# Output tiles of an attention and gated MLP kernel turned by VectorE's block transposes instead of TensorE's

## The diff under test

The output leaves `ps_out` by VectorE's block transpose, which turns each block of 32 partitions by 32 elements in its place. VectorE reads the two banks of `ps_out` with one such instruction each and writes `stage`. The copies to `out_t`, `turn_out` and the copies from `ps_aux` go. The buffer `out_t` and five semaphores go as well, and one, `staged`, is new. TensorE's first projection of the next tile now waits for `staged`.

After block transposes a partition holds tokens, but only 32 channels of each block of partitions. So that the channels of a token's row come out in runs of 64, the columns of w_out are put in another order when its high and low parts are made (`by_block`, `piece_block`), and `wo_lo_piece` becomes two instructions of 512 elements. A group of 32 partitions then holds a quarter of each output row, 64 channels or 256 bytes, and each tile is stored by four DMAs, one for each group. Tokens are now laid out as `(j p)`, so v is loaded in runs of 1 KB.

```diff
-    vv = v.rearrange("b (p j) c -> b p j c", p=P)
-    ov = out.rearrange("(b p j) c -> b p j c", b=B, p=P)
+    vv = v.rearrange("b (j p) c -> b p j c", p=P)
+    ov = out.rearrange("(b m l) (i d) -> i b l m d", b=B, l=BL, d=C // QUADS)
...
+        def by_block(w, fs, h):
+            return w[:, fs, h * P:(h + 1) * P].rearrange("p f (i l) -> p f i l", l=BL)
+
+        def piece_block(buf, h):
+            return piece_buf[buf].rearrange("p (f i h l) -> p h f i l", i=QUADS, h=H, l=BL)[:, h, :, :, :]
...
-                sp.wait_ge(staged_act, staged)
-                sp.wait_ge(staged_dve, staged)
-                sp.dma_start(ov[b, :, bass.ds(TC * (t - TILES * b), n), :],
-                             stage[:, odd, 0:n * C].rearrange("p (j c) -> p j c", c=C))\
-                    .then_inc(slot_dma[odd], 16)
+                sp.wait_ge(staged, stored)
+                for q in range(QUADS):
+                    sp.dma_start(ov[q, b, :, bass.ds(TC * QUADS * (t - TILES * b), n * QUADS), :],
+                                 stage[q * BL:(q + 1) * BL, odd, 0:n * C].rearrange("l (m d) -> l m d", m=n * QUADS))\
+                        .then_inc(slot_dma[odd], 16)
...
-            def project(tile, f, n):
+            def project(tile, f, n, clear=False):
 
                 U = NF * tile + f
                 pe.wait_ge(hid_split, U + 1)
+                if clear:
+                    pe.wait_ge(staged, tile)
...
-                    turn_out(t, n)
-                    project(t + 1, 0, nx)
+                    project(t + 1, 0, nx, clear=True)
                 else:
                     project(t, NF - 1, n)
-                    pe.wait_ge(staged_act, t + 1)
-                    pe.wait_ge(staged_dve, t + 1)
-                    turn_out(t, n)
...
             def wo_hi_piece(piece, buf):
-                half = WO_CHUNKS // 2
-                for s in range(2):
-                    at = WO_CHUNKS * piece + s * half
-                    nc.scalar.activation(wo_hi[:, at:at + half, :], piece_buf[buf][:, s * half * C:(s + 1) * half * C]
-                                         .rearrange("p (f c) -> p f c", c=C), ACT.Copy).then_inc(wpiece_hi, 1)
+                fs = slice(WO_CHUNKS * piece, WO_CHUNKS * (piece + 1))
+                for h in range(H):
+                    nc.scalar.activation(by_block(wo_hi, fs, h), piece_block(buf, h), ACT.Copy).then_inc(wpiece_hi, 1)
...
-                act.wait_ge(out_mm, NF * (t + 1))
-                nc.scalar.activation(out_t[:, 0, 0:n * P], ps_out[0][:, 0:n * P], ACT.Copy).then_inc(out_act, 1)
-                if nx:
                     unit(t + 1, 1, nx)
-                act.wait_ge(out_turned, t + 1)
-                act.wait_ge(slot_dma[odd], PIECE_DMAS + 16 * i)
-                nc.scalar.activation(stage[:, odd, 0:2 * C], ps_aux[0][:, 0:2 * C], ACT.Copy)\
-                    .then_inc(staged_act, 1)
...
-                nc.vector.tensor_tensor(wo_lo[:, fs, :], piece_buf[buf].rearrange("p (f c) -> p f c", c=C),
-                                        fl(wo_hi[:, fs, :]), ALU.subtract).then_inc(wpiece, 1)
+                for h in range(H):
+                    last = nc.vector.tensor_tensor(by_block(wo_lo, fs, h), piece_block(buf, h),
+                                                   fl(by_block(wo_hi, fs, h)), ALU.subtract)
+                last.then_inc(wpiece, 1)
...
                 dve.wait_ge(out_mm, NF * (t + 1))
-                nc.vector.tensor_copy(out_t[:, 1, 0:n * P], ps_out[1][:, 0:n * P]).then_inc(out_dve, 1)
+                dve.wait_ge(slot_dma[odd], PIECE_DMAS + STORE * i)
+                for h in range(H):
+                    last = nc.vector.transpose(
+                        stage[:, odd, 0:n * C].rearrange("p (m h l) -> p h m l", h=H, l=BL)[:, h, :, :],
+                        ps_out[h][:, 0:n * P].rearrange("p (m l) -> p m l", l=BL))
+                last.then_inc(staged, 1)
                 if nx:
                     unit(t + 1, 1, nx)
-                dve.wait_ge(out_turned, t + 1)
-                dve.wait_ge(slot_dma[odd], PIECE_DMAS + 16 * i)
-                nc.vector.tensor_copy(stage[:, odd, 2 * C:n * C], ps_aux[1][:, 0:(n - 2) * C])\
-                    .then_inc(staged_dve, 1)
```

More of the change, by code:

```diff
@@ L53, in attention_gated_mlp @@
     NEWTON = 12
+    BL = 32
+    QUADS = P // BL
+    STORE = 16 * QUADS
     assert H == 2 and TILES == 12 and GV_PIECES == 6 and WO_PIECES == 3 and B == 2 and AHEAD == 4
@@ L102, in attention_gated_mlp @@
         hid_lo = sb("hid_lo", [P, 2, TC * P], f32r)
-        out_t = sb("out_t", [P, H, TC * P])
         stage = sb("stage", [P, 2, GW])
@@ L187, in attention_gated_mlp @@
         out_mm = sem("out_mm")
[L189 to L195, removed]
+        staged = sem("staged")
         def fl(ap):
@@ L312, in step @@
                 t = value(2 * i + odd)
-                turned, staged = value(t + 1), value(t + 2)
+                turned, stored = value(t + 1), value(t + 1)
                 if groups:
@@ L353, in _ @@
             for slot in range(2):
-                sp.wait_ge(slot_dma[slot], PIECE_DMAS + 16 * ALL // 2)
+                sp.wait_ge(slot_dma[slot], PIECE_DMAS + STORE * ALL // 2)
         @block.gpsimd
@@ L473, in project @@
                 last.then_inc(out_mm, 1)
[L475 to L484, removed]
             pe.wait_ge(first_in, 32)
@@ L544, in step @@
                             pe.wait_ge(s_added, t + 2)
-                        else:
-                            pe.wait_ge(staged_act, t + 1)
-                        pe.wait_ge(staged_dve, t + 1)
                         turn_v(t + 1, 1 - odd, i + odd + 1, nx)
@@ L631, in x_scale, with xt @@
                 last.then_inc(xn_act, 1)
-            def xt(x, slot, n, first=False):
+            def xt(x, slot, n):
                 act.wait_ge(x_turned, x + 1)
@@ L636, in xt @@
                     last = nc.scalar.activation(xt_hi[:, slot, h, 0:n * P], ps_aux[h][:, 0:n * P], ACT.Copy)
-                    if first and h == 0:
-                        last.then_inc(staged_act, 1)
                 last.then_inc(xt_hi_done, 1)
@@ L708, in _ @@
             wo_hi_piece(0, 1)
-            xt(0, 0, TC, first=True)
+            xt(0, 0, TC)
             act.wait_ge(raw_in[1], 32 * (TILES // RING + 1) + 32)
@@ L880, in xt @@
                                                    fl(xt_hi[:, slot, h, 0:n * P]), ALU.subtract)
-                    if first and h == 0:
-                        last.then_inc(staged_dve, 1)
                 last.then_inc(xt_done, 1)
```

## The computation

```python
qn = q / (np.linalg.norm(q, axis=1, keepdims=True) + 1e-06)
kn = k / (np.linalg.norm(k, axis=1, keepdims=True) + 1e-06)
s = kn.transpose(0, 2, 1) @ qn / tau
a = softmax(s)                              # with 1e-09 added to the sum
x = (v @ a).reshape(12032, 256)
xn = x / np.sqrt(np.mean(x * x, -1, keepdims=True) + 1e-06) * rms_g
g = xn @ w_gate
out = (g / (1 + np.exp(-g)) * (xn @ w_val)) @ w_out
```

## Baseline

| | us |
|---|---|
| Median of three runs | 1391.71 |
| The three runs | 1390.07 to 1392.17 |
| Span of the profiled execution, first to last instruction | 1388.8 |
| TensorE busy, matmuls | 1372.5 |
| VectorE busy | 646.8 |
| ScalarE busy | 557.7 |
| DMA, mean over the span | 39 GB/s |

### One profiled run, no edit

How to read it: one execution, slowest core, us unless ns; L and a number is a source line. 1 busy time by engine, 2 the same in 40 slices (tenths; PEclk the granted TensorE clock), 3 DMA queues, 4 the chain that set the end, 5 groups by cost and what they waited for, 6 DMA issues and landing times.

```text
span 1388.8 us, 18598 instructions
## 1 busy us (share of the span) xinstructions
PE 1372.5 (99%) x6780; PEld 1169.4 (84%) x6780; DVE 646.8 (47%) x1197; ACT 557.7 (40%) x1056; POOL 0.8 (0%) x7
## 2 busy tenths in 40 slices
PE   8999999999999999999999999999999999999998
PEld 7878888888888888888899888888888888888888
DVE  4865454454544544454444434434434344344343
ACT  5654444344443443334343333333333333333332
POOL 0000000000000000000000000000000000000000
PEclk9999999999999999999999999999999999999999
DMA  8730110101101000000000000000000000000000
GB/s 298 277 121 1 62 60 0 60 0 60 60 0 60 0 30 30 1 31 27 1 31 28 1 31 31 0 30 0 30 30 0 30 30 0 30 30 0 27 16 12
DMA packets 19335, 54.50 MB, mean 39 GB/s; under 512 B 2146, under 2 KB 7010, under 8 KB 19298
## 3 DMA queue, kind: packets, MB, share of 16 engines
q1 hardware_dynamic: 19298, 54.01, 11.2%
HBM read 41.68 MB, written 12.32 MB: 39 GB/s over the span
## 4 chain that ended last, share of the span: by engine, by line
PE 96%; DVE 1%; DMA 1%; ACT 1%; issue 0%; SPq 0%; DVEq 0%; ACTq 0%
PE ps_gate L373 28%; PE ps_val L373 28%; PE ps_out L373 27%; PE ps_aux L373 7%; PE ps_aux L382 2%; PE ps_aux L482 1%; PE ps_aux L426 1%; PE ps_aux L449 1%; DMA raw<-in_k_dram 1%; PE ps_out L382 0%; DVE sqr_acc L771 0%; DVE wgv_lo L913 0%; ACT sqr L577 0%; DVE hid L890 0%; ACT hid_hi L651 0%
## 5 line engine op out<-in xcount | busy, mean ns | idle before, releaser
L890 DVE TENSOR_TENSOR hid<-ps_val,sg 128x512 f32<-128x512 f32 (+1 forms) x288 | 195.8, 680 | 424.4 <-PE ps_val L373 420.5
L651 ACT ACTIVATE hid_hi<-hid 128x512 fp32r<-128x512 f32 (+1 forms) x288 | 179.5, 623 | 445.8 <-DVE hid L890 445.8
L895 DVE TENSOR_TENSOR hid_lo<-hid,hid_hi 128x512 fp32r<-128x512 f32 (+1 forms) x288 | 196.2, 681 | 201.6 <-ACT hid_hi L651 201.6
L647 ACT ACTIVATE sg<-ps_gate 128x512 f32<-128x512 f32 (+1 forms) x288 | 170.1, 591 | 249.5 <-PE ps_gate L373 248.4
L373 PE MATMUL ps_gate<-xt_hi,wgv_hi 128*128 128x512 f32 (+1 forms) x576 | 226.4, 393 | 1.7 <-DVE xt_lo L879 1.7
L373 PE MATMUL ps_out<-hid_hi,wo_hi 128*128 128x512 f32 (+1 forms) x576 | 223.8, 389 | 1.2 <-DVE hid_lo L895 1.2
L373 PE MATMUL ps_gate<-xt_lo,wgv_hi 128*128 128x512 f32 (+1 forms) x576 | 222.0, 385 | 0.0
L373 PE MATMUL ps_gate<-xt_hi,wgv_lo 128*128 128x512 f32 (+1 forms) x576 | 222.0, 385 | 0.0
L373 PE MATMUL ps_out<-hid_hi,wo_lo 128*128 128x512 f32 (+1 forms) x576 | 221.9, 385 | 0.0
L373 PE MATMUL ps_val<-xt_hi,wgv_hi 128*128 128x512 f32 (+1 forms) x576 | 221.7, 385 | 0.0
L373 PE MATMUL ps_val<-xt_hi,wgv_lo 128*128 128x512 f32 (+1 forms) x576 | 221.7, 385 | 0.0
(11 more groups left out here) (107 smaller groups left out, 1123.2 us busy)
## 6 DMA issues: line engine op xcount, KB each, us to landing
v_in<-in_v_dram SPq DMA_DIRECT2D x22, 512.0 KB, 4.2
out_dram<-stage SPq DMA_DIRECT2D x22, 512.0 KB, 2.9
raw<-in_q_dram SPq DMA_DIRECT2D x21, 512.0 KB, 4.4
raw<-in_k_dram SPq DMA_DIRECT2D x21, 512.0 KB, 5.2
stage<-in_moe_w_out_dram SPq DMA_DIRECT2D x6, 256.0 KB, 2.9
raw<-in_q_dram SPq DMA_DIRECT2D x3, 384.0 KB, 5.0
raw<-in_k_dram SPq DMA_DIRECT2D x3, 384.0 KB, 6.0
xn<-in_moe_w_gate_dram SPq DMA_DIRECT2D x3, 256.0 KB, 5.1
```

The source lines that it names most:

```text
L647: nc.scalar.activation(sg[:, s, 0:n * P], ps_gate[s][:, 0:n * P], ACT.Silu).then_inc(silu_done, 1)
L651: nc.scalar.activation(hid_hi[:, s, 0:n * P], hid[:, s, 0:n * P], ACT.Copy)\
L890: nc.vector.tensor_tensor(hid[:, s, 0:n * P], ps_val[s][:, 0:n * P], sg[:, s, 0:n * P], ALU.mult)\
L895: nc.vector.tensor_tensor(hid_lo[:, s, 0:n * P], hid[:, s, 0:n * P], fl(hid_hi[:, s, 0:n * P]), ALU.subtract).then_inc(hid_split, 1)
```

## On the chip

The edit saved 1.4% of the run time.

| | us |
|---|---|
| Before, median of 4 runs | 1390.91 (1390.07 to 1392.17) |
| Changed, median of 4 runs | 1371.19 (1370.35 to 1373.21) |
| Ratio | 0.9863, 95% interval 0.9849 to 0.9877 |
| Forecast | 1374.0 (1370.5 to 1381.0) |

The change takes 19.7 us, 1.4%, off the kernel's time.

A forecast was written before the change was run, and what follows sets the result against it. TensorE, busy 1372.5 of 1388.8 us, was taken as the bound. Transposes -20.3, wait +0.25, start +0.1 and tail +2.3 sum to -17.65, a span of 1371.1; with 2.9 to the median, 1374.0 us, range 1370.5 to 1381.

The forecast's parts named there:

- Transposes removed: TensorE's queue at tile boundaries: 22 x 0.89 us plus 0.68 us at tile 11 go, 20.3 us in all.
- rival C: TensorE's time did not go to the transposes and its queue closes the gap only in part: 1376 to 1380; chance 0.03.
- D: Duration of one VectorE block transpose of 512 elements, taken as 0.683 us from a PSUM to SBUF copy.
- Rival A: A VectorE block transpose costs 1.22 us, so TensorE stalls 17.6 us at boundaries: 1392, no change; chance 0.08.
- its slower end: Block transposes from 1.27 us, every 0.1 us more costing 4.6 us; at 2.24 us each, 1440 or more; chance 0.04.
- 2D - 1.68: TensorE's stall at a boundary for two transposes of duration D; none up to 0.84 us each.
- The wait behind tile 10: VectorE comes late at the boundary behind tile 10, so TensorE stalls 0.25 us, once.
- The tail: After the last projection: the last store's 96 packets per engine at 47 ns end later, +2.3 us.
- The low end, 1371.3: The forecast with 256-byte packets at 18 ns, the tail then -0.4 us: 1371.3.
- B: Each 256-byte store write costs twice 47 ns, so the tail pays 4.5 us more: 1378.5; chance 0.12.
- B': The store delays the v load behind it, above 120 ns per packet: 1381 at the edge, 1410 at 130 ns; chance 0.03.
- From span to median: The median of runs stands 2.9 us above the profiled span of before, so 2.9 us is added to 1371.1.

The follow-up runs named there:

- e2_pe_dummies: The changed kernel with TensorE's eight transposes put back at their old place, read and waited for by no one: 1391.54 us, ratio 1.0000.
- e1_rows_only: The kernel before with only the token layout changed, v loaded and output stored in runs of 1 KB: 1391.32 us, ratio 1.0002.
- e6_long_store: The changed kernel with one DMA in 1 KB runs for each tile's store, channels and tokens not put back in order: 1373.37 us, ratio 0.9872.

## Afterwards

### Why the prediction was right, and where a size was off

Point by point, by the prediction's own steps:

- *Transposes removed, -20.3 us.* Right. The steps became 20.2 us shorter, with one wait in them; a boundary went from 2.48 to 1.59 us; and put back without a reader (e2_pe_dummies), the transposes cost the same again. That puts rival C out as well. The 2.0 us that might have stayed, had the slow first matmul belonged to the wait, did not: e2 shows that it belongs to the transposes.
- *D, the price of a block transpose, 0.683 us from the copy.* Right: 0.692. The estimate of 0.71 us from the Trainium skill (VectorE: DVE Perf Modes, The three transpose paths) was close too; by the slope of the copies, 683 and 553 ns, it should have read 0.70. Rival A (1.22 us) and its slower end are out for this reason, not because the room is larger than said: three and four transposes per tile lose what the room of the trace gives, once 0.1 us of restart is added to each wait, a term that the prediction's 2D - 1.68 lacked. The 1.68 itself came out by luck: the hand-over takes 0.15 us and not 0.03, and the room is 1.73 and not 1.62, which gives 2D - 1.67.
- *The wait behind tile 10, 0.25 us.* Right in place and kind, too small in size: 0.42 us by starts, 0.49 with the restart. Here the room is no wider than in the kernel before (699.78 - 698.74 = 1.04 us, before 1.05), so the longer hand-over shows. The profile's own 0.25 agrees with the forecast only because it counts from another point.
- *The start, +0.1 us; the layout of v, 0.* Consistent: e1_rows_only shows the layout at 0. The split `wo_lo` takes 3.8 us over three pieces where it took 3.6; that 0.1 us of it reaches the kernel's time lies far below the scatter of the start and is argued, not shown.
- *The tail, +2.3 us.* This is the term that was mis-sized: it measured +0.3. I took 47 ns for a 256-byte packet, from the nearest row, where the line through the rows of 1 and 3 KB gave 18. Measured: 1.8 us of busy DMA engines for 96 packets each, 19 ns. With +0.3 for the tail the sum is -19.65, and the medians are 19.7 apart. The low end, 1371.3, had the right price, but that the median, 1371.19, meets it is partly luck. Its tail, -0.4, is 0.7 us too short (the DMA engines are busy until 4.1 us behind the start of the transposes and not 3.7, and the span ends 1.3 us after that and not 1.0), and the time it starts from is 0.8 too long, as the last point says.
- *Rivals B and B', short writes that cost double or more.* Out: 19 ns is under the 47 that B wanted doubled. The read-modify-write below 512 B, which the Trainium skill (DMA: Bandwidth & Descriptors, Specifications) states, may take place; it doesn't show as time here. The v load behind the store was issued at 1228.41, 15 us before v was turned.
- *From span to median, +2.9 us.* A weak step. It subtracts one execution's span from the median of others. Each run of the changed kernel is 1.8 us longer than its own span. It puts the forecast on 1391.71, the median of three runs, where four gave 1390.91. These 0.8 us and the tail's 2.0 are the whole miss, 1374.0 against 1371.19. That the span forecast of 1371.1 met the profiled 1371.4 is luck: the tail in it was 2.0 us too long, and that execution's start was 2.5 us longer than the one of before.

Where the gain came from, in one line: 20.2 us in the steps, less 0.3 in the tail, with the start unchanged within its scatter.

### What to carry to other kernels

When one engine is the chain, cost a removed instruction from its neighbours' starts, not from its own duration: the eight transposes showed as 1.03 us of records, were 0.79 us in the queue, and were worth 0.89. Before moving the work to an idle engine, write down when that engine is free and when the bound engine arrives, because half of its time idle is no cover by itself: the same two instructions cost nothing ahead of a unit and 131 us behind it. And price a small transfer by a line through two sizes, if the trace has them, beside the nearest size: here, in the one case tested, the line gave 18 ns, the nearest size 47, and 19 was measured.

### What the runs showed that I had not expected

A 256-byte write to HBM cost 19 ns of a DMA engine, 1.8 us for 1536 of them, two fifths of the 47 of a 1 KB write (e6_long_store), with no sign of a penalty. A block transpose on VectorE costs the same from PSUM (692 ns for 512 float32 elements) as from SBUF (686), and 1.3% more than a plain copy. TensorE starts 0.15 us behind the end of the transposes that it waits for. Waits of 0.3 and 0.9 us cost it 0.1 us beyond themselves and left its clock at 1.00, while 22 of 23 waits of 3.2 to 3.6 us were followed by a fall to the lower level, 1.2 GHz, some 50 us lost in all.
